# Gate and value products of the first layer: high and low part of x in one 512-column matmul

**Profiler page.** One profiled execution on the slowest core, in us unless ns is written; L12 is line 12 of the kernel. 1 busy time (PEld: TensorE's weight loads), 2 busy tenths in 40 slices (PEclk: granted clock), 3 DMA queues, 4 the chain that ended last, 5 costly groups with the idle time before them and its releaser, 6 DMA issues.

```text
span 589.8 us, 13805 instructions
## 1 busy us (share of the span) xinstructions
PE 555.5 (94%) x5908; PEld 486.9 (83%) x5908; DVE 291.8 (49%) x554; ACT 246.8 (42%) x538; POOL 105.2 (18%) x131
## 2 busy tenths in 40 slices
PE   5678978999999999999999999999999999999997
PEld 4567867888988898898889999888888888888885
DVE  3859848773675378456835477412132121322211
ACT  3264685447526552843375456322232222322222
POOL 4824502262046015402500000000000000000000
PEclk8559999999999999999999999999999999999999
DMA  9124253102110201120000910000001000010001
GB/s 261 57 87 143 82 144 87 34 3 54 39 34 3 66 29 35 28 66 3 2 4 12 409 66 1 1 0 1 0 1 54 1 0 1 0 55 0 1 0 54
DMA packets 10669, 28.35 MB, mean 48 GB/s; under 512 B 1840, under 2 KB 4848, under 8 KB 9840
## 3 DMA queue, kind: packets, MB, share of 16 engines
q1 hardware_dynamic: 10208, 26.88, 14.1%
q10 hardware_dynamic: 400, 0.58, 0.4%
HBM read 24.51 MB, written 2.36 MB: 46 GB/s over the span
## 4 chain that ended last, share of the span: by engine, by line
PE 75%; ACT 10%; DVE 8%; issue 4%; DMA 1%; POOL 1%; ACTq 0%; DVEq 0%
PE v_ps L935 8%; PE g_ps L935 8%; PE v_ps L937 7%; PE g_ps L937 7%; PE g_ps L936 7%; PE v_ps L936 7%; PE o_ps L941 7%; PE o_ps L935 4%; PE o_ps L937 4%; PE o_ps L936 4%; PE o_ps L942 3%; PE a_ps L852 3%; ACT arena L513 3%; ACT arena L521 2%; DVE w_lo L341 2%
## 5 line engine op out<-in xcount | busy, mean ns | idle before, releaser
L792 DVE TENSOR_TENSOR hid<-v_ps,hid 128x256 f32<-128x256 f32 (+1 forms) x108 | 55.4, 513 | 199.7 <-PE v_ps L937 179.6
L629 ACT ACTIVATE h_both<-hid 128x256 fp32r<-128x256 f32 (+1 forms) x108 | 52.7, 488 | 156.0 <-DVE hid L792 155.9
L613 ACT ACTIVATE hid<-g_ps 128x256 f32<-128x256 f32 (+1 forms) x108 | 49.1, 454 | 141.4 <-PE g_ps L937 141.1
L935 PE MATMUL g_ps<-x_hi,w_hi 128*128 128x256 f32 (+1 forms) x324 | 105.7, 326 | 0.9 <-DVE w_lo L341 0.9
L935 PE MATMUL v_ps<-x_hi,w_hi 128*128 128x256 f32 (+1 forms) x324 | 105.2, 325 | 0.4 <-DVE hid L792 0.4
L937 PE MATMUL v_ps<-x_hi,w_lo 128*128 128x256 f32 (+1 forms) x324 | 103.1, 318 | 0.3 <-issue 0.3
L936 PE MATMUL v_ps<-x_lo,w_hi 128*128 128x256 f32 (+1 forms) x324 | 103.0, 318 | 0.0
L936 PE MATMUL g_ps<-x_lo,w_hi 128*128 128x256 f32 (+1 forms) x324 | 103.0, 318 | 0.0
L937 PE MATMUL g_ps<-x_hi,w_lo 128*128 128x256 f32 (+1 forms) x324 | 103.0, 318 | 0.0
L459 POOL TENSOR_TENSOR arena<-arena 112x256 f32<-112x256 f32 x82 | 79.9, 992 | 86.3 <-PE a_ps L852 75.4
L941 PE MATMUL o_ps<-h_both,w_hi 128*128 128x512 f32 x216 | 82.1, 410 | 3.0 <-DVE w_lo L341 2.7
(11 more groups left out here) (72 smaller groups left out, 700.0 us busy)
## 6 DMA issues: line engine op xcount, KB each, us to landing
x<-wts SPq DMA_DIRECT2D x18, 384.0 KB, 5.4
arena<-wts SPq DMA_DIRECT2D x6, 1152.0 KB, 11.0
arena<-w_t SPq DMA_DIRECT2D x6, 448.0 KB, 3.5
arena<-r_t SPq DMA_DIRECT2D x12, 192.0 KB, 3.2
arena<-v_s SPq DMA_DIRECT2D x6, 384.0 KB, 3.1
arena<-k_t SPq DMA_DIRECT2D x5, 448.0 KB, 3.8
out<-x SPq DMA_DIRECT2D x4, 384.0 KB, 3.4
out<-x SPq DMA_DIRECT2D x3, 256.0 KB, 2.2
```

The source lines that it names most:

```text
L613: nc.scalar.activation(hid[:, i % 2, 0:width(n)], g_ps[:, 0:width(n)], ACT.Copy if ITEMS[n][0] else ACT.Silu).then_inc(gated_done, 1)
L629: nc.scalar.activation(h_part(i, h_hi), hid[:, i % 2, 0:width(n)], ACT.Copy)\
L792: nc.vector.tensor_tensor(both, v_ps[:, 0:width(n)], both, ALU.mult).then_inc(hid_done, 1)
L935: nc.tensor.matmul(o, w_hi[w][:, f], hi, start=start, stop=False)
```

**Starting point.**

| | before |
|---|---|
| median of 3 runs | 592.18 us (592.0 to 592.58) |
| the profiled execution's own time | 591.63 us |
| its span | 589.8 us |
| TensorE (PE) busy | 555.5 us, 94% |
| weight loads (PEld) busy | 486.9 us, 83% |
| VectorE (DVE) busy | 291.8 us, 49% |
| ScalarE (ACT) busy | 246.8 us, 42% |
| GpSimd (POOL) busy | 105.2 us, 18% |

**Task.**

```python
for t in range(S):                       # attention, B=2, H=8, S=768, D=48
    cur = einsum('bhd,bhe->bhde', u[None] * kt, vt)
    y[:, :, t] = einsum('bhd,bhde->bhe', rt, state + cur)
    state = wt[:, :, :, None] * state + einsum('bhd,bhe->bhde', kt, vt)
...
xn = x / rms * rms_g                     # first layer: 1536 tokens, 384 -> 1536 -> 384
g = xn @ w_gate
silu = g * (1.0 / (1.0 + np.exp(-g)))
val = xn @ w_val
x = silu * val @ w_out
...
return ((x @ w_a) * (x @ w_b)) @ w_out2  # second layer, same sizes
```

**Modification.** In the first layer x_hi and x_lo lie side by side, and a gate or value product is one matmul of w_hi with both parts (512 columns, into two halves of the bank), followed by w_lo with x_hi into the first half. In every step ScalarE copies the second half to memory and VectorE adds the first half to it, for the gate and for the value; Silu then reads the sum from memory, and so does the multiplication. A bank is free when the sum is made. The second layer is as before.

```diff
-        x_hi = sb("x_hi", [P, 2, KD, N], F32R)
-        x_lo = sb("x_lo", [P, 2, KD, N], F32R)
+        x_both = sb("x_both", [P, 2, 2, KD, N], F32R)
+        x_hi, x_lo = x_both[:, 0], x_both[:, 1]
...
# ScalarE, step
-                nc.scalar.activation(hid[:, i % 2, 0:width(n)], g_ps[:, 0:width(n)],
-                                     ACT.Copy if ITEMS[n][0] else ACT.Silu).then_inc(gated_done, 1)
+                if n >= NQ:
+                    nc.scalar.activation(hid[:, i % 2, :], g_ps[:, :], ACT.Copy).then_inc(gated_done, 1)
+                else:
+                    if i >= 2:
+                        act.wait_ge(hid_done, i - 1)
+                    nc.scalar.activation(hid[:, i % 2, N:2 * N], g_ps[:, N:2 * N], ACT.Copy).then_inc(gate_copied, 1)
                 if n + 1 < NQ:
                     attention(n + 1, 3 * j)
+                if n < NQ:
+                    act.wait_ge(gate_added, i + 1)
+                    nc.scalar.activation(hid[:, i % 2, 0:N], hid[:, i % 2, 0:N], ACT.Silu).then_inc(gated_done, 1)
...
+                if n < NQ:
+                    act.wait_ge(val_done, i + 1)
+                    nc.scalar.activation(hid[:, i % 2, N:2 * N], v_ps[:, N:2 * N], ACT.Copy).then_inc(val_copied, 1)
                 act.wait_ge(hid_done, i + 1)
...
# VectorE, step
+                if n < NQ:
+                    low = hid[:, i % 2, N:2 * N]
+                    dve.wait_ge(gate_copied, i + 1)
+                    nc.vector.tensor_tensor(both, g_ps[:, 0:N], low, ALU.add).then_inc(gate_added, 1)
                 if n + 1 < NQ:
                     attention(n + 1, 3 * j)
...
-                dve.wait_ge(gated_done, i + 1)
-                dve.wait_ge(val_done, i + 1)
-                nc.vector.tensor_tensor(both, v_ps[:, 0:width(n)], both, ALU.mult).then_inc(hid_done, 1)
+                if n < NQ:
+                    dve.wait_ge(val_copied, i + 1)
+                    nc.vector.tensor_tensor(low, v_ps[:, 0:N], low, ALU.add).then_inc(val_added, 1)
+                    dve.wait_ge(gated_done, i + 1)
+                    dve.wait_ge(val_added, i + 1)
+                    nc.vector.tensor_tensor(both, low, both, ALU.mult).then_inc(hid_done, 1)
...
# TensorE, up and step
-                    last = three(bank[:, 0:width(n)], (slice(None), mat, j), slice(k * P, (k + 1) * P),
-                                 x_cols(n, k, x_hi), x_cols(n, k, x_lo), k == 0, k == KD - 1)
+                    w, f = (slice(None), mat, j), slice(k * P, (k + 1) * P)
+                    if n < NQ:
+                        last = two_sums(bank[:, :], w, f, x_both[:, :, n % 2, k], k == 0, k == KD - 1)
...
-                    pe.wait_ge(gated_done, i)
+                    pe.wait_ge(gate_added if i <= NQ * NJ else gated_done, i)
...
-                    pe.wait_ge(hid_done, i)
+                    pe.wait_ge(val_added if i <= NQ * NJ else hid_done, i)
```

More of the change, by code:

```diff
@@ L247, in build @@
         gated_done, hid_done = sem("gated_done"), sem("hid_done")
+        gate_copied, gate_added = sem("gate_copied"), sem("gate_added")
+        val_copied, val_added = sem("val_copied"), sem("val_added")
         hhi_done, hlo_done = sem("hhi_done"), sem("hlo_done")
@@ L788, in step @@
                     add_out(n - 1, range(1, KD))
-                dve.wait_ge(gated_done, i + 1)
-                dve.wait_ge(val_done, i + 1)
-                nc.vector.tensor_tensor(both, v_ps[:, 0:width(n)], both, ALU.mult).then_inc(hid_done, 1)
+                if n < NQ:
[4 more added lines that the diff above has]
+                    nc.vector.tensor_tensor(both, low, both, ALU.mult).then_inc(hid_done, 1)
+                else:
+                    dve.wait_ge(gated_done, i + 1)
+                    dve.wait_ge(val_done, i + 1)
+                    nc.vector.tensor_tensor(both, v_ps[:, :], both, ALU.mult).then_inc(hid_done, 1)
                 if j == NJ - 1 and NQ - 1 <= n < NI - 1:
@@ L947, in up @@
                         pe.wait_ge(xlo_done, x_split_n(n, k))
-                    last = three(bank[:, 0:width(n)], (slice(None), mat, j), slice(k * P, (k + 1) * P),
-                                 x_cols(n, k, x_hi), x_cols(n, k, x_lo), k == 0, k == KD - 1)
+                    w, f = (slice(None), mat, j), slice(k * P, (k + 1) * P)
+                    if n < NQ:
+                        last = two_sums(bank[:, :], w, f, x_both[:, :, n % 2, k], k == 0, k == KD - 1)
+                    else:
+                        last = three(bank[:, 0:width(n)], w, f, x_cols(n, k, x_hi), x_cols(n, k, x_lo),
+                                     k == 0, k == KD - 1)
                 return last
```

**After the run.** Run time went up by 14.9%.

The changed kernel takes 681.16 us (median of 4 runs, 679.6 to 681.85) against 592.38 us before: a ratio of 1.1491, 95% interval 1.1472 to 1.151. The forecast of 600 us, with a range up to 610, had the sign right and a tenth of the size.

A forecast was written before the change was run, and what follows sets the result against it. TensorE was taken to bound the first layer. Waits of 11 us against 2.9 us saved made the kernel 8 us slower than its 592.38 us, so 600 us, with a range of 589.5 to 610 us.

The forecast's parts named there:

- The gain on TensorE: First layer, TensorE: issue time saved by wider matmuls, 0.04 us per step, 2.9 us over the 72 steps.
- The added work: First layer, two more 256-column readings per step on each engine: 55 us in all on ScalarE, 61 us on VectorE.
- Neither sets the end by itself: Stretch 95 to 140 us, some 12 steps: added work brings ScalarE to 33.6 and VectorE to 42 of 45 us.
- The waits, put at 11 us: First layer, VectorE's uneven load: 2 us lost per chunk in five chunks, 1 us in the first item.
- The place I named: Where a chunk's first attention levels meet the output halves' additions: VectorE's queue has no gap, 2 us lost per chunk.
- The gate bank freed by VectorE: First layer: the gate bank is now freed by VectorE too, no longer by ScalarE alone; no separate size given.

**Why the prediction was wrong.**

The main cause of the 89 us is a serial loop of handoffs between ScalarE and VectorE in the steps of the first layer, 64 of which, of 72, became longer by over 0.1 us. Each engine takes its work in program order, and the change put two more rounds between them into a step: ScalarE copies, VectorE adds, ScalarE does Silu and copies again, VectorE adds, multiplies, and so on to the low part of h; then come weight splits or attention work, and only behind these the next step's gate addition, which frees the bank for TensorE. In the last of the six items, which has no attention, the chain of waits was all TensorE before and has no TensorE line of any size after: a step with one weight split is a loop of 4.22 us (5.09 with two) against TensorE's 3.22. In the items with attention the same waits hold up the attention work behind them: in items 2 to 5, 54 us longer, TensorE's listed waits grew from 4.8 to 43.9 us.

- **The gain on TensorE, 2.9 us: right.** The wide matmuls alone, with nobody adding the halves, ran in 587.96 us, 4.4 us faster (2.8 to 6.2). A pair took 0.347 us where three narrow matmuls took 0.36.
- **The added work, 0.77 us per step on ScalarE and 0.85 us on VectorE: right.** The copies took 367 to 384 ns and the additions 422 to 425 ns at the median; the engines' busy time grew by 48.8 and 52.5 us where the sum had 55 and 61.
- **"Neither sets the end by itself", since VectorE would be busy 42 of 45 us at most: this is the step that failed.** It weighed busy time against the stretch, and what counts is how long one step's operations take in series: 4.22 us in the last item against TensorE's 3.22. (The stretch of 45 us holds 9 steps and not 12, by the reads of the gate bank, so that VectorE's sum would have been 39 us; that makes the mistake no smaller.) VectorE was busy 38 of 58 us in the last item and TensorE still waited. With the same work on constants, so that no engine waits for the other, the kernel took 618.76 us, 26.4 us more than before, with as much VectorE time as the changed kernel. With all the waits and each added operation cut to 8 of 256 columns it took 639.42 us, 47.5 us more, with 20 of the 52.5 us of added VectorE time.
- **The waits, put at 11 us: mis-sized by a factor of over eight (the 88.8 us lost and the 4.4 us gained make 93), and in the wrong places.** I gave 2 us to each of five chunks where attention's first levels and the additions of the output halves meet, 1 us to the first item, and nothing to the last. Measured, the items lost 18.4, 15.1, 13.6, 13.9, 11.5 and 18.5 us, the last one the most. The place I named is real: with the value product alone in the new form, VectorE stood 1.36 us waiting for ScalarE's copy there, and TensorE 1.90 us for the mask behind it. But nearly every step pays, not a few per chunk.
- **Silu's place: not in the sum at all.** The change puts Silu behind attention's work in ScalarE's queue. Once per item with attention that work and Silu each load a function table, 1.28 us each, and both loads now stand in front of the value copy: in the third item VectorE waited 2.97 us for it and TensorE 2.54 us for the low part of h, and the step after took 7.18 us in place of 3.23. With the value product alone in the new form, where Silu keeps its place, that step took 4.57 us; no run moved Silu by itself, so its share is not shown.
- **The gate bank freed by VectorE: seen, not followed up.** TensorE does wait for the gate addition (1.15 us in a step of the last item). That the bank is freed late follows from the loop: with only the place of the weight splits changed in the last item, all work and all banks as they were, that item fell from 58.4 to 47.9 us and the kernel from 681.16 to 672.33 us.
- **Which half costs more: my forecast after the result was wrong too.** From the last item's loop I expected the gate half to cost nearly twice the value half (627 and 612 us). Alone, the gate product in the new form gave 636.26 us and the value product 639.55 us. In the last item the gate did cost more (47.4 against 45.7 us), but where attention runs beside it, the value addition stands before work that TensorE needs.

What stays open is the share of TensorE's clock. The mean granted clock fell from 0.971 to 0.937. At the end of the last item TensorE had stood still for 3.3 us, and the stretches 450 to 453, 453 to 456 and 456 to 459 us show (us, busy time of PE, PEld, DVE, ACT, POOL, granted clock, DMA share, GB/s):

```profile
450.00:453.00 3.00, 0.29 (x1) 0.32 (x2) 1.62 (x5) 1.98 (x7) 0.00 (x0) 0.97 0.00 0
453.00:456.00 3.00, 3.00 (x8) 2.32 (x8) 3.00 (x5) 1.88 (x3) 0.00 (x0) 0.50 0.02 5
456.00:459.00 3.00, 3.00 (x14) 2.43 (x14) 0.40 (x2) 0.60 (x1) 0.00 (x0) 0.96 0.00 0
```

The middle one is the lower of the two levels, 1.2 GHz, and 512-column matmuls start 0.43 us apart in it, 0.23 us after it. Before the change the granted clock was 1.00 in each of the six items; after it 0.03 to 0.13 are lacking. Each item's length times what its clock lacks comes to some 26 us, an upper bound of the clock's part, since TensorE was often not on the chain. The loss doesn't need it: with each added operation cut to 8 columns the third item ran at 1.00 (columns as above) and was still 7.3 us longer than before, about half of the 13.6 us of the full change.

```profile
180.72:242.29 61.57, 53.78 (x762) 44.22 (x754) 36.98 (x98) 31.37 (x94) 14.64 (x21) 1.00 0.11 31
```

But it seems to cost something: in the kernel with the weight splits moved in the last item, the fourth item has the changed kernel's instructions and took 70.6 us at a clock of 0.90, against 68.3 us at 0.95. The work on constants and the waits alone explain 73.9 of the 88.8 us; the bound of the clock's part is 4 and 8 us in those two kernels and 26 us in the changed one, so the 15 us that are left may in part be the clock. The falls come with the waits, and no run of the changed kernel went without them.

The Trainium skill, page "Perfetto Trace Analysis", section "Identifying the Most-Contended Engine", says to find the bottleneck by occupancy and to work first on the engine with the most of it; for TensorE it goes by the share of the weight loads and by the arithmetic done, not by the matmuls' busy share. Here that points away from the cause: TensorE has the highest share on the page of the changed kernel, 86% for matmuls and 70% for weight loads, and yet the chain of the last item runs through two engines that are busy 66% and 55% of it (38.2 and 32.0 of 58 us). The measurement decides. The next section of the Trainium skill's page, "Optimization Strategy", asks which semaphore a gap waits for and which instruction raises it; here that is the gate addition, and the loop stands behind it.

**What to carry to other kernels.**

Before adding an operation that one engine hands to another in every step, sum the durations of one step's operations in series, once around, with all that stands between them in the queues, until the first operation of the next step; if that is longer than the step of the engine that bounds the kernel, the loop becomes the bound, however idle each engine is. Here a saving of 0.06 us of TensorE time per step (4.4 us over 72 steps) was not worth two more rounds between two queues. Where such rounds can't be avoided, place other work of the queue where it waits for the partner, and not between the last operation of one step and the first of the next: that alone took 10.5 us off one item of 58. An operation that is moved behind others in its queue waits for all that stands there, table loads included; count that in the loop too.

**What the runs showed of the hardware that was not expected.**

A VectorE multiplication of 128x256 elements starts 0.34 us after the addition before it when it needs nothing from that one, but 0.53 us after when it needs its result. The first is from the kernel with the added work on constants, the second from the changed kernel, both in the last item:

```profile
365.80 0.42 DVE L808 TENSOR_TENSOR hid<-ones 128x256 f32<-128x256 f32 x1
366.14 0.42 DVE L823 TENSOR_TENSOR hid<-v_ps,hid 128x256 f32<-128x256 f32 x1
```

```profile
417.28 0.42 DVE L808 TENSOR_TENSOR hid<-v_ps,hid 128x256 f32<-128x256 f32 x1 [0.76 <-ACT hid L636]
417.81 0.43 DVE L811 TENSOR_TENSOR hid<-hid 128x256 f32<-128x256 f32 x1
```

So the dependent pair cost the first one's whole duration (0.42 us) and 0.11 us more, while the independent one overlaps. And cutting an addition from 256 to 8 columns took it from 0.42 to 0.16 us, not to a thirtieth. The Trainium skill, page "VectorE: DVE Perf Modes", section "The TRN2 errata", gives (N+151)/0.96 ns for a float32 addition of N elements per partition, which it found exact at 512 and 2048. Worked out from it for 256 and 8 elements, 424 and 166 ns are an estimate; the traces agree with both (0.42 and 0.16 us).
